# A gated two-layer network behind linear attention: the last period's output products, copies and stores by channel block

### What is the reference?

```python
for t in range(S):                       # attention: B=4, H=8, S=768, D=48
    state = alpha[:, :, t, :, None] * state + einsum('bhd,bhe->bhde', k[:, :, t], v[:, :, t])
    y[:, :, t] = einsum('bhd,bhde->bhe', q[:, :, t], state)
x = y as (3072, 384)
h = x @ w_in;  x = (h * sigmoid(1.702 * h)) @ w_out      # first layer
h = x @ w_in2; out = (h - tanh(h)) @ w_out2              # second layer, all float32
```

### What was edited?

The last `down` is replaced by `last_down`. It waits for the high half of the gate, makes the two products with it for blocks 0 and 1, waits for the low half, ends blocks 0 and 1 with it, and then makes the three products of block 2. Each finished block is signalled by itself (`o_last`). ScalarE copies block 0, VectorE block 1, and ScalarE block 2 in two halves, one for each batch. SyncE stores blocks 0 and 1 and the first half of block 2, and ScalarE issues the store of the second half. All other token blocks are stored as before, through a helper.

```diff
@@ -271,6 +271,7 @@
         xhi_done, xlo_done = sem("xhi_done"), sem("xlo_done")
         h_done, sg_done, g_done = sem("h_done"), sem("sg_done"), sem("g_done")
         gh_done, gl_done, o_done = sem("gh_done"), sem("gl_done"), sem("o_done")
+        o_last, last_copied = sem("o_last"), [sem(f"last_copied{n}") for n in range(4)]
         o_copied, o_stored, out_stored = sem("o_copied"), sem("o_stored"), sem("out_stored")
         block = ctx.enter_context(nc.Block())
 
@@ -319,6 +320,23 @@
 
         def x_at(T):
             return 6 if T >= L1B - 1 else X_AT.get(T, 10)
+
+        def out_tokens(T, z0, z1):
+
+            bb, third = divmod(T - L1B, CHUNKS * 2 * C // TB)
+            t0 = third * TB // 2
+            return outT.rearrange("c (b t) -> c b t", t=SEQ)[:, 2 * bb + z0:2 * bb + z1, t0:t0 + TB // 2]
+
+        def half_of(m, z):
+
+            return (O[:, m, z * TB // 2:(z + 1) * TB // 2].rearrange("p (u t) -> p u t", t=C),
+                    pO[m][:].rearrange("p (u z t) -> p u z t", z=2, t=C)[:, :, z, :])
+
+        def store_third(eng, m, z0, z1):
+
+            eng.dma_start(out_tokens(ALLB - 1, z0, z1)[m * P:(m + 1) * P, :, :],
+                          O[:, m, z0 * TB // 2:z1 * TB // 2].rearrange("p (z t) -> p z t", z=z1 - z0)
+                          ).then_inc(out_stored, 16)
 
         def by_batch(o):
             return o.rearrange("p (z u t) -> p u z t", z=2, t=C)
@@ -443,13 +461,18 @@
             for T in range(L1B, ALLB):
                 if T + 1 < ALLB:
                     load_x(T + 1)
+                if T == ALLB - 1:
+                    break
                 sp.wait_ge(o_copied, KC * (T + 1))
-                bb, third = divmod(T - L1B, CHUNKS * 2 * C // TB)
                 for z in range(2):
-                    t0 = (2 * bb + z) * SEQ + third * TB // 2
-                    sp.dma_start(outT[:, t0:t0 + TB // 2].rearrange("(m p) t -> p m t", p=P),
+                    sp.dma_start(out_tokens(T, z, z + 1)[:, 0, :].rearrange("(m p) t -> p m t", p=P),
                                  O[:, :, z * TB // 2:(z + 1) * TB // 2]).then_inc(out_stored, 16)
-            sp.wait_ge(out_stored, 32 * L2B)
+            for m in range(KC - 1):
+                sp.wait_ge(last_copied[m], 1)
+                store_third(sp, m, 0, 2)
+            sp.wait_ge(last_copied[2], 1)
+            store_third(sp, KC - 1, 0, 1)
+            sp.wait_ge(out_stored, 32 * (L2B + 1))
 
 
         @block.gpsimd
@@ -692,6 +715,25 @@
                                                 start=(f == 0 and n == 0), stop=(f == NF - 1 and n == len(terms) - 1))
                 last.then_inc(o_done, 1)
 
+            def last_down():
+
+                N = ALLB * NF - 1
+                c, hi, lo = columns(N), slice_of(1, 0, NF - 1), slice_of(1, 1, NF - 1)
+
+                def product(m, wt, g, stop=False):
+                    return nc.tensor.matmul(pO[m][:], wt[:, m * P:(m + 1) * P], g[:, c], start=False, stop=stop)
+
+                pe.wait_ge(gh_done, N - L1P + 1)
+                for m in range(2):
+                    product(m, hi, GH)
+                    product(m, lo, GH)
+                pe.wait_ge(gl_done, N - L1P + 1)
+                for m in range(2):
+                    product(m, hi, GL, True).then_inc(o_last, 1)
+                product(2, hi, GH)
+                product(2, lo, GH)
+                product(2, hi, GL, True).then_inc(o_last, 1)
+
             def visit(j):
                 item_outputs(j - 1)
                 if j < ITEMS:
@@ -708,8 +750,10 @@
                     up(N)
                     if N in VISITS:
                         visit(VISITS[N])
+                elif N < ALLB * NF - 1:
+                    down(N)
                 else:
-                    down(N)
+                    last_down()
 
 
         @block.scalar
@@ -813,9 +857,15 @@
                 for side, F in enumerate((N - (L1B - 1) * NF - 3, N - (L1B - 1) * NF - 4)):
                     if 0 <= F < NF:
                         w_high2(side, F)
-            act.wait_ge(o_done, ALLB * NF)
-            for m in (0, 2):
-                copy_block(ALLB - 1, m)
+            act.wait_ge(out_stored, 32 * (L2B - 1))
+            act.wait_ge(o_last, 1)
+            nc.scalar.activation(by_batch(O[:, 0, :]), pO[0][:].rearrange("p (u z t) -> p u z t", z=2, t=C), ACT.Copy
+                                 ).then_inc(last_copied[0], 1)
+            act.wait_ge(o_last, KC)
+            nc.scalar.activation(*half_of(KC - 1, 0), ACT.Copy).then_inc(last_copied[2], 1)
+            nc.scalar.activation(*half_of(KC - 1, 1), ACT.Copy).then_inc(last_copied[3], 1)
+            act.wait_ge(last_copied[3], 1)
+            store_third(act, KC - 1, 1, 2)
 
 
         @block.vector
@@ -1061,7 +1111,10 @@
                         copy_block(T - 1)
                 if f == x_at(T) and PLAIN <= T + 1 < ALLB:
                     x_low(T + 1)
-            copy_block(ALLB - 1)
+            dve.wait_ge(out_stored, 32 * (L2B - 1))
+            dve.wait_ge(o_last, 2)
+            nc.vector.tensor_copy(by_batch(O[:, 1, :]), pO[1][:].rearrange("p (u z t) -> p u z t", z=2, t=C)
+                                  ).then_inc(last_copied[1], 1)
 
 
 # ---- launch: one core ----
```

### What did one profiled run look like?

How to read it: one execution, slowest core, us unless ns; L and a number is a source line. 1 busy time by engine, 2 the same in 40 slices (tenths; PEclk the granted TensorE clock), 3 DMA queues, 4 the chain that set the end, 5 groups by cost and what they waited for, 6 DMA issues and landing times.

```text
span 989.6 us, 22147 instructions
## 1 busy us (share of the span) xinstructions
PE 951.5 (96%) x9312; PEld 821.4 (83%) x9312; DVE 532.3 (54%) x1350; ACT 333.1 (34%) x681; POOL 281.2 (28%) x314
## 2 busy tenths in 40 slices
PE   3499999999999999999999999999999999999997
PEld 2399999999999988888888888888888888888886
DVE  7578998778787777675221213434334333343332
ACT  1252333332333332333233544333233333333332
POOL 3354556555655654453000542000000000000000
PEclk9599999999999999999999999999999999999999
DMA  8734332432332432321203332020020020200000
GB/s 207 196 76 87 65 76 56 95 65 57 93 72 59 105 74 45 102 51 20 63 10 104 96 96 88 1 64 1 0 65 1 1 65 1 64 1 0 33 1 33
DMA packets 136501, 59.08 MB, mean 60 GB/s; under 512 B 114256, under 2 KB 131792, under 8 KB 136400
## 3 DMA queue, kind: packets, MB, share of 16 engines
q1 hardware_dynamic: 130320, 50.90, 20.8%
q10 hardware_dynamic: 6080, 6.75, 2.3%
HBM read 43.47 MB, written 14.16 MB: 58 GB/s over the span
## 4 chain that ended last, share of the span: by engine, by line
PE 91%; DVE 5%; DMA 1%; ACT 1%; ACTq 1%; issue 1%; SPq 0%; DVEq 0%
PE pO L691 40%; PE pH L667 27%; PE pX L667 10%; PE pX L564 3%; PE pZ L626 2%; PE pZ L588 2%; PE pH L662 2%; PE pZ L597 2%; PE pZ L547 2%; DVE scores L939 2%; PE pX L576 1%; DVE w_lo L945 1%; PE pZ L617 1%; DMA attn_out<-y 1%; ACTq L723 1%
## 5 line engine op out<-in xcount | busy, mean ns | idle before, releaser
L691 PE MATMUL pO<-g_hi,w_hi 128*128 128x512 f32 (+2 forms) x624 | 231.6, 371 | 0.8 <-DVE g_lo L955 0.8
L691 PE MATMUL pO<-g_hi,w_lo 128*128 128x512 f32 (+2 forms) x624 | 227.5, 365 | 0.0
L691 PE MATMUL pO<-g_lo,w_hi 128*128 128x512 f32 (+2 forms) x624 | 227.5, 365 | 0.0
L955 DVE TENSOR_TENSOR g_lo<-g,g_hi 128x512 fp32r<-128x512 f32 (+2 forms) x208 | 134.4, 646 | 164.3 <-ACT g_hi L801 164.1
L667 PE MATMUL pH<-x_hi,w_hi 128*128 128x512 f32 (+2 forms) x480 | 171.8, 358 | 0.7 <-ACT g L796 0.7
L667 PE MATMUL pH<-x_hi,w_lo 128*128 128x512 f32 (+2 forms) x480 | 171.4, 357 | 0.0
L667 PE MATMUL pH<-x_lo,w_hi 128*128 128x512 f32 (+2 forms) x480 | 171.4, 357 | 0.0
L801 ACT ACTIVATE g_hi<-g 128x512 fp32r<-128x512 f32 (+2 forms) x208 | 121.3, 583 | 78.0 <-DVE g L1058 74.5
L796 ACT ACTIVATE g<-pH 128x512 f32<-128x512 f32 (+3 forms) x144 | 65.7, 456 | 213.7 <-PE pH L667 182.7
L691 PEld LDWEIGHTS pO<-g_hi,w_hi 128*128 128x128 f32 x624 | 117.4, 188 | 23.1 <-DVE g_lo L955 1.2
L691 PEld LDWEIGHTS pO<-g_lo,w_hi 128*128 128x128 f32 x624 | 117.5, 188 | 16.9
(11 more groups left out here) (68 smaller groups left out, 1197.8 us busy)
## 6 DMA issues: line engine op xcount, KB each, us to landing
v<-v_l SPq DMA_DIRECT2D x96, 48.0 KB, 2.4
attn_out<-y SPq DMA_DIRECT2D x96, 48.0 KB, 2.0
x_raw<-hidden SPq DMA_DIRECT2D x6, 768.0 KB, 6.0
out_t<-o SPq DMA_DIRECT2D x12, 384.0 KB, 3.5
alpha<-a_t SPq DMA_DIRECT2D x24, 128.0 KB, 3.0
w_raw<-w_in ACTq DMA_DIRECT2D x4, 768.0 KB, 11.0
w_raw<-w_out ACTq DMA_DIRECT2D x4, 768.0 KB, 13.3
w_raw<-w_in SPq DMA_DIRECT2D x16, 192.0 KB, 2.4
```

Of the source, the lines that this page charges most:

```text
L691: last = nc.tensor.matmul(pO[m][:, 0:w], wt[:, m * P:(m + 1) * P], g, start=(f == 0 and n == 0), stop=(f == NF - 1 and n == len(terms) - 1))
L955: nc.vector.tensor_tensor(GL[:, columns(N)], g_raw(N), GH[:, columns(N)].bitcast(F32), ALU.subtract).then_inc(gl_done, 1)
```

### How fast was the old version?

| | before |
|---|---|
| time, median of 3 runs (lowest to highest) | 992.46 us (991.89 to 992.53) |
| the profiled execution's own time | 991.4 us |
| its span in the profile | 989.6 us |
| TensorE matmul busy | 951.5 us (96%) |
| VectorE busy | 532.3 us (54%) |
| ScalarE busy | 333.1 us (34%) |
| share of TensorE in the chain that ended last | 91% |
| mean granted TensorE clock | 0.989 of full speed |

### Did it help?

The kernel needs nearly the same time, 0.19% less.

| | before | after |
|---|---|---|
| time, median of 20 runs each (lowest to highest) | 991.99 us (991.28 to 993.02) | 990.21 us (989.23 to 991.37) |
| ratio, 95% interval | | 0.9981 (0.9974 to 0.9987) |
| span of the profiled execution | 989.6 us | 987.6 us |
| start of the last subtraction for `g_lo` | 981.27 us | 981.36 us |
| from there to the end of the span ("the tail") | 8.33 us | 6.24 us |

The kernel became 1.78 us faster by the medians. The interval of the ratio stands for a gain of 1.3 to 2.6 us. Single executions of one kernel differ by about 2 us, and in the traces of this study the last subtraction starts anywhere from 981.27 to 982.82 us, so the parts of the change are compared by the tail of each trace: the page's span less the start of the last subtraction. A tail is read to 0.05 us and a difference of two tails to 0.1 us.

The account below looks back on a forecast made before the run. One chain at the span's end was taken to set the time: low half of the gate, nine products, output copies, stores. Together a gain of 2.0 to 2.25 us on 992.46 gave 990.4 us, range 989.7 to 991.2.

Parts of the forecast that it names:

- The wait for the low half: Last nine products: four needing only the gate's high half run ahead, so the nine end near 983.63 us, 0.73 us earlier.
- The first store: Start of the result's output: first issue at about 983.3 us, its bytes starting 0.95 us later, at 984.25.
- The last store: After the last product only block 2's half copies remain; final issue at about 984.4 to 984.45 us instead of 985.94.
- The bytes: Output at the end: 786 KB take 2.25 us at up to 350 GB/s; the span ends about 0.85 us later.
- the slower case of the sum: End of the span at 987.6 us instead of 987.35, if gaps between four smaller stores cost 0.3 us.
- The sum: Whole end of the kernel: a gain of 2.0 to 2.25 us on a time of 992.46 us.
- The way to slower: Second queue, long idle, starts late; its small store ends over 2 us after the others: 994.6 us; slower had chance 0.03.

### Why was the prediction right, and which of its steps missed?

The main cause of the gain is that the first store of the result is issued earlier, so that its bytes begin to move earlier. Before, both stores were issued after the last product and two copies in a row on ScalarE: the first went out 4.22 us after the start of the last subtraction for `g_lo`. After, block 0 is ended, copied and stored by itself, and its store is issued 2.16 us after that start, while the last product still runs. The first bytes follow 0.9 to 0.95 us behind the issue in both kernels, the 786 KB move at the same 350 GB/s, and the end follows the bytes. So the tail, from the start of that subtraction to the end of the span, fell from 8.33 to 6.24 us, by 2.09, where the first issue moved by 2.06. No byte of the result moves while products run: the last product ends at 983.74 us and the bytes begin at about 984.45. What now lies beside the products are the copy of block 0 and the time between its store's issue and its first bytes.

In five traces the tail is the first issue plus nearly the same time: 4.11 us before, 4.09 with the new order of products alone, 4.08 with the whole change, 4.11 with the copies of blocks 0 and 1 swapped between the engines, and 4.11 with a semaphore for each block. With all four stores on one queue it is 4.22. In two it is another: 4.74 with the new copies and stores but the old order of products, where the stream of bytes paused, and 3.69 with a third of the bytes left out.

The measured time fell from 991.99 to 990.21 us, ratio 0.9981 (0.9974 to 0.9987).

- **The wait for the low half.** The prediction gave 0.73 us for letting four products on the high half run ahead. Measured, the nine products end 0.71 us earlier against the start of the subtraction (2.38 instead of 3.09 us). With the new order of products alone the tail fell by 0.72 us, to 7.61. Right.
- **The first store.** It said an issue at 983.3 us and first bytes at 984.25. The issue was at 983.52, and the full rate began at about 984.45. Of the miss of 0.22 us, 0.09 is the later start of the whole last period. The prediction did not say how it came to 983.3, so the remaining 0.13 belongs to no one term. Measured, block 0's last product began at 982.41, ScalarE's copy 0.49 us after that and took 0.60, and the store was issued 0.02 us behind the copy.
- **The last store.** It said that the last store is issued at 984.4 to 984.45. ScalarE's issue was at 984.45, but SyncE's third began at 984.6 and took until 985.13: this step missed. It took block 1 as copied "beside the products" without a time. VectorE's copy of block 1 began 0.87 us after the start of the product that ended the block, where ScalarE's copies began 0.42 to 0.50 us after theirs; so the store of block 1 was issued only at about 984.2, and that of block 2's first half behind it. It can have cost little here: block 0's 262 KB need 0.75 us at the full rate, so they ran until about 985.2, and block 1's first bytes came at about 985.15 (an estimate: its issue and 0.95 us). For block 0 it costs 0.5 us: with the two engines' copies swapped the first store went out 0.50 us later and the tail was 6.77 us.
- **The bytes.** It said 2.25 us at the full rate, perhaps 0.3 us of gaps, and 0.85 us from the last byte to the end. The trace has bytes at 315 to 361 GB/s from 984.5 to 986.5 with no gap, the last at about 986.75, and the end at 987.6. The size and the rate were right, and there were no gaps. That the end fits the slower case of the sum, 987.6 with 0.3 us of gaps, is luck: the bytes began 0.2 us later than forecast, and this took the place of gaps that never came. No gap is not a matter of course: with the old order of products and the new stores the stream paused for nearly 0.5 us, since the copy of block 1 began 0.73 us later.
- **The sum.** It said 2.0 to 2.25 us of gain, on a median of 992.46 from three runs, so 990.4. The tail gives 2.09. The twenty runs of before have a median of 991.99, and the measured gain is 1.78; the 0.3 us between that and the tail lie inside the interval. That 990.4 comes within 0.2 us of the measured 990.21 is in part luck: the base was 0.47 us too high, and the gain of 2.06 us in it 0.28 us too large. It held faster by over 0.2% for likelier (0.54) than within 0.2% (0.43). The ratio of 0.9981 lies just within 0.2%, and its interval holds both sides.
- **The way to slower.** It feared that the second queue, ScalarE's, idle since early in the kernel, would start late and end its small store over 2 us after the others. ScalarE's store landed 2.5 us after its issue, SyncE's like one beside it 2.6. The second queue is also worth little: with all four stores issued by SyncE the last issue ended 0.52 us later and the tail was 6.41 us, 0.17 more.

The two halves of the change do not simply stand side by side. The order of products alone gave 0.72 us, the copies and stores by block alone 1.16 (tail 7.17), both 2.09, which is 0.2 more than their sum. With the old order of products the first store was issued only 0.27 us later than in the whole change, but the stream paused for 0.44 us between block 0 and block 1; the new order brings the ends of blocks 0 and 1 within 0.23 us of each other, and there was no pause. That makes 0.71 of the 0.93 us between the two tails; what the other 0.2 us are is not shown. There the last issue, 0.85 us later, was the closer measure. It is not what sets the end in general: with one queue it ended 0.52 us later and the tail grew by 0.17, and with the copies swapped it ended 0.31 us later and the tail grew by 0.53, as the first issue did (0.50).

The end is near another limit. With the store of block 1 left out, a third of the bytes, the tail was 5.85 us, only 0.39 less, though 262 KB need 0.75 us at 350 GB/s. The last small store was still issued 3.10 us after the subtraction began and needed 2.3 us to land, and the span ended 0.4 us behind that.

The Trainium skill, "DMA: Bandwidth & Descriptors", section "Issuing engines are not separate DMA queues", says that starting transfers from several engines saves only the time of issuing them; the 0.17 us of the second queue, less than the 0.52 us by which the last issue moved, agree.

A store of 131 KB took 2.5 and 2.6 us from issue to landing in the whole change, and 2.3 (ScalarE) and 2.0 us (SyncE) with block 1's bytes left out. About 0.95 us lay between the first store's issue and its first bytes, and about 0.5 us between the last byte (986.75) and the last landing (984.6 + 2.6 = 987.2). The Trainium skill, "DMA: Bandwidth & Descriptors", section "Anatomy of one DMA", fits a transfer on GpSimd's path as 2.0 us and the bytes at 436 GB/s, so by that page, as an estimate, 2.3 us for 131 KB. It puts most of the fixed part behind the last byte. The stores here went from SyncE and ScalarE: their 2.0 to 2.3 us are near that estimate, but the larger part lay ahead of the first byte, and for these queues the measurement decides.

What was not settled: why VectorE's copy starts 0.4 us later than ScalarE's after a product in the midst of others. It is not the block (with the copies swapped, VectorE's copy of block 0 began 0.87 us after the product too) and not the shared semaphore (with one for each block it was again 0.87). Behind the very last product, before the change and with the new order alone, both engines' copies began together, 0.42 and 0.44 us after its start. But those two kernels also have VectorE's old code there, which waits for the products first and then for the earlier stores, where the new code waits for the stores first. Whether the products that follow or this order of waits makes the difference, no run shows.

### What carries over to other kernels?

At the end of a kernel, look at when the first byte of the result moves, not only at when the last product ends. Storing each block as it is ended moves that point forward: here the first store was issued 0.2 us before the last product ended, where it had been 1.13 us behind it, and the end of the kernel moved by as much as the first issue did. The next block must be copied before the bytes of the last are through, or the stream pauses; the order of the last products is worth choosing for that. The block that ends first should be handed to the engine that takes it up fastest, which was worth 0.5 us here. A second queue was worth 0.17 us.

### What was not expected of the hardware?

- VectorE's copy from an output block began 0.86 to 0.87 us after the start of the block's last product in all six traces with the new copies, where further products followed, for block 1 as for block 0. In the two with the old copies, behind the last product of all, it began 0.42 and 0.44 us after that product's start. ScalarE's copies began 0.42 to 0.50 us after it in all eight.
- Two ScalarE copies of 128x256 started 0.28 us apart, though each lasts 0.38 us (983.77 and 984.05), and two of 128x512 took 1.09 us together where one takes 0.60. Halving block 2's copy made its first half ready at 984.16, but SyncE issued that half's store only at 984.6, behind block 1's; the two halves took 0.66 us in all instead of 0.60.
